# Column tiles for the sums and numerators of linear attention, with a reordered TensorE step

## The edit

The sums (`key_values`) are made by two matmuls in the place of one, each with 64 of the 128 k features as the stationary operand and with 65 moving columns (64 of v, one of ones) in the place of 128; they write the lower and the upper 64 partitions of the bank. VectorE copies the sums in two instructions, the second of which spreads the column of sums over 64 columns. The numerators and denominators get a bank each: the denominators of both heads come first, each from a 64-column stationary operand into its half of the partitions, then the numerators. ScalarE copies the denominators of both heads in one instruction, VectorE multiplies both heads in one. In TensorE's order `key_values(1)` moves from between `transpose_q(1)` and `transpose_q(2)` to ahead of `numerators(1)`, so that those two transposes follow each other. ScalarE's and VectorE's orders stay. The block of ones lies in the upper 64 columns for all tiles of v. The semaphore counts follow.

```diff
@@ -186,8 +186,7 @@
             ps_k = [pb(f"ps_k{i}") for i in range(2)]
             ps_qT = pb("ps_qT")
             ps_kv = pb("ps_kv")
-            ps_num1, ps_num0 = pb("ps_num1"), pb("ps_num0")
-            ps_num = [ps_num0, ps_num1]
+            ps_num, ps_den = pb("ps_num"), pb("ps_den")
 
             consts = sem("consts")
             phi_in = sem("phi_in")
@@ -311,7 +310,7 @@
                     if last:
                         on, par_was = before(pair, 2)
 
-                        pool.wait_ge(xo_done, 4 * (i - 1))
+                        pool.wait_ge(xo_done, 2 * (i - 1))
 
                         pool.dma_start(x_dram[2 * (on & 1) + par_was, :, on >> 1, :],
                                        xo[par_was][:, :]).then_inc(xo_stored[par_was], 16)
@@ -370,9 +369,11 @@
                         for s in range(2):
                             at = (2 * h + s) * P
                             for x in range(SPLIT):
-                                ins = nc.tensor.matmul(ps_kv[:, at:at + P], kp[mpar][:, (SPLIT - 1) * h + x, s, :],
-                                                       vv[mpar][:, SPLIT * h + x, :],
-                                                       start=(x == 0), stop=(x == SPLIT - 1))
+                                for half in (slice(0, P // 2), slice(P // 2, P)):
+                                    ins = nc.tensor.matmul(ps_kv[half, at:at + DH + 1],
+                                                           kp[mpar][:, (SPLIT - 1) * h + x, s, half],
+                                                           vv[mpar][:, SPLIT * h + x, 0:DH + 1],
+                                                           start=(x == 0), stop=(x == SPLIT - 1))
                         if h:
                             ins.then_inc(kv_done, 1)
 
@@ -385,13 +386,14 @@
 
                             pe.wait_ge(qexp_done, NC * (j + 1))
                             pe.wait_ge(kv_copied, j + 1)
-                        for h in range(2):
-
-                            wait(pe, xo_done, 4 * j + 2 * c + h - 1)
-                            at = h * SEQ + c * HS
+                        for bank, cols, free in ((ps_den, slice(DH, P), den_done), (ps_num, slice(0, DH), xo_done)):
+
+                            wait(pe, free, 2 * j + c)
                             for s in range(2):
-                                ins = nc.tensor.matmul(ps_num[h][:, 0:HS], kvs[jpar][:, 2 * h + s, :],
-                                                       eq[jpar][:, s, at:at + HS], start=(s == 0), stop=(s == 1))
+                                for h in range(2):
+                                    at = h * SEQ + c * HS
+                                    ins = nc.tensor.matmul(bank[h * DH:(h + 1) * DH, 0:HS], kvs[jpar][:, 2 * h + s, cols],
+                                                           eq[jpar][:, s, at:at + HS], start=(s == 0), stop=(s == 1))
                             ins.then_inc(num_done, 1)
 
                     if part != "end":
@@ -399,9 +401,9 @@
                         project(0)
                         project(1)
                         transpose_q(0)
+                        key_values(1)
                         numerators(1)
                         transpose_q(1)
-                        key_values(1)
                         transpose_q(2)
                         project(2)
                     if part != "begin":
@@ -453,13 +455,10 @@
                         if not (mid, last)[c]:
                             return
                         j = m if c == 0 else m - 1
-                        for h in range(2):
-                            act.wait_ge(num_done, 4 * j + 2 * c + h + 1)
-
-                            wait(act, xo_done, 4 * (j - 1) + 2 * c + 2)
-                            nc.scalar.activation(rden[c][h * DH:(h + 1) * DH, :],
-                                                 ps_num[h][(1 - h) * DH:(2 - h) * DH, 0:HS],
-                                                 ACT.Copy, bias=1e-6).then_inc(den_done, 1)
+                        act.wait_ge(num_done, 4 * j + 2 * c + 1)
+
+                        wait(act, xo_done, 2 * (j - 1) + c + 1)
+                        nc.scalar.activation(rden[c][:, :], ps_den[:, 0:HS], ACT.Copy, bias=1e-6).then_inc(den_done, 1)
 
                     now, pair_before = (load, pair, i), (mid, mp, m)
                     if part != "end":
@@ -510,25 +509,26 @@
                         dve.wait_ge(kv_done, m + 1)
 
                         wait(dve, num_done, 4 * (m - 1))
-                        nc.vector.tensor_copy(kvs[mpar].rearrange("p g w -> p (g w)"),
-                                              ps_kv[:, :]).then_inc(kv_copied, 1)
+                        sums = ps_kv[:, :].rearrange("p (g w) -> p g w", w=P)
+                        nc.vector.tensor_copy(kvs[mpar][:, :, 0:DH], sums[:, :, 0:DH])
+                        nc.vector.tensor_copy(kvs[mpar][:, :, DH:P],
+                                              sums[:, :, DH:DH + 1].to_broadcast([P, 4, DH])).then_inc(kv_copied, 1)
 
                     def normalise(c, between=lambda: None):
                         if not (mid, last)[c]:
                             between()
                             return
                         j, (jn, jpar) = (m, mp) if c == 0 else (m - 1, (n - 1, par))
-                        dve.wait_ge(den_done, 4 * j + 2 * c + 2)
+                        dve.wait_ge(den_done, 2 * j + c + 1)
                         nc.vector.reciprocal(rden[c][:, :], rden[c][:, :]).then_inc(rden_done, 1)
                         dve.wait_ge(rden_done, 2 * j + c + 1)
                         if c == 0:
 
                             wait(dve, xo_stored[jpar], 16 * jn)
                         between()
-                        for h in range(2):
-                            on = slice(h * DH, (h + 1) * DH)
-                            nc.vector.tensor_tensor(xo[jpar][on, c * HS:(c + 1) * HS], ps_num[h][on, 0:HS],
-                                                    rden[c][on, :], ALU.mult).then_inc(xo_done, 1)
+                        dve.wait_ge(num_done, 4 * j + 2 * c + 2)
+                        nc.vector.tensor_tensor(xo[jpar][:, c * HS:(c + 1) * HS], ps_num[:, 0:HS],
+                                                rden[c][:, :], ALU.mult).then_inc(xo_done, 1)
 
                     if part != "end":
                         subtract_max(0)
@@ -716,7 +716,7 @@
                             if first and f == 3:
 
                                 sp.wait_ge(num_done, 4 * PAIRS)
-                                sp.wait_ge(xo_done, 4 * PAIRS)
+                                sp.wait_ge(xo_done, 2 * PAIRS)
                                 load_x(1, 1)
                                 load_small()
                             if f == 2 and split and not first:
@@ -924,7 +924,7 @@
                         for j in range(BT):
                             if f == 0 and first and j == BT - 1:
 
-                                pe.wait_ge(xo_done, 4 * PAIRS)
+                                pe.wait_ge(xo_done, 2 * PAIRS)
                             if f == 0:
 
                                 wait(pe, (x2_act, x2_dve)[j // 2], 2 * i + j % 2 - 1)
@@ -1745,9 +1745,8 @@
     v_pad = np.zeros((pairs, p, tiles + 1, 2 * d), v.dtype)
     for t in range(tiles + 1):
         one = slice(0, half if t == first - 1 else p) if t < first else slice(half if t == first else 0, p)
-        at = 0 if t < first else d
-        v_pad[:, one, t, at:at + d] = rows[:, t if t < first else t - 1, one]
-        v_pad[:, one, t, d - at:2 * d - at] = 1.0
+        v_pad[:, one, t, 0:d] = rows[:, t if t < first else t - 1, one]
+        v_pad[:, one, t, d:2 * d] = 1.0
     w_in = np.asarray(inputs["moe_w_in"]).reshape(p, h * d // p, -1, 512).transpose(0, 2, 1, 3)
     modality = np.asarray(inputs["moe2_modality_id"]).reshape(b * s // p, p).T
     return {"qk_t": qk_t, "v_pad": v_pad.reshape(pairs, p, -1), "moe_w_in": w_in, "moe2_modality_id": modality}
```

## The computation

```python
def _attn_ref(q, k, v, w_phi):          # (8, 8, 576, 64) each; w_phi (64, 128)
    def phi(x):
        proj = np.einsum('bhsd,df->bhsf', x, w_phi)
        proj = proj - np.max(np.abs(proj), axis=-1, keepdims=True)
        return np.concatenate([np.exp(proj), np.exp(-proj)], axis=-1)
    q_p, k_p = (phi(q), phi(k))
    kv = np.einsum('bhsf,bhsd->bhfd', k_p, v)
    z = np.sum(k_p, axis=2)
    num = np.einsum('bhsf,bhfd->bhsd', q_p, kv)
    den = np.einsum('bhsf,bhf->bhs', q_p, z)[..., None] + 1e-06
    return (num / den).astype(np.float32)
```

## Where the time went without the edit

| | before |
|---|---|
| time, median of 3 runs | 1751.7 us (1749.82 to 1752.35) |
| profiled execution: time, span | 1749.79 us, 1748.2 us |
| TensorE (PE) busy | 1707.3 us, 98% |
| VectorE (DVE) busy | 1147.7 us, 66% |
| ScalarE (ACT) busy | 757.3 us, 43% |
| from 300 to 400 us of the span, in the attention: PE, DVE, ACT busy | 98.36, 88.40, 72.85 us of 100 |
| granted TensorE clock in that stretch | 1.00 |

### Profiler output for the unedited kernel

The page is one execution under the profiler, slowest core; times in us unless marked ns, Lnnn a source line. Parts: engine busy times, 40 slices in busy tenths (PEclk is TensorE's granted clock), DMA queues, the critical chain, the costliest instruction groups (busy, mean ns, idle before and its releaser), DMA issues. The chain is left out here.

```text
span 1748.2 us, 30318 instructions
## 1 busy us (share of the span) xinstructions
PE 1707.3 (98%) x9347; PEld 1432.5 (82%) x9348; DVE 1147.7 (66%) x1998; ACT 757.3 (43%) x1744; POOL 456.6 (26%) x580
## 2 busy tenths in 40 slices
PE   7999999999999999999999999999899999999996
PEld 6888888887788888888888888888688888888885
DVE  5888888887867877787787777776633333232332
ACT  5777777775444444444454544433212111111111
POOL 2222222223333232323232323220222121121211
PEclk9999999999999999999999999999899999999999
DMA  4444444434553444435363535332261133115600
GB/s 164 136 154 142 146 148 141 156 119 148 194 184 144 165 160 157 166 137 185 132 190 138 186 138 187 133 109 97 80 235 49 36 140 129 47 37 220 245 32 17
DMA packets 82829, 241.55 MB, mean 138 GB/s; under 512 B 16065, under 2 KB 16450, under 8 KB 77392
## 3 DMA queue, kind: packets, MB, share of 16 engines
q1 hardware_dynamic: 72400, 212.29, 34.9%
q0 software_dynamic: 10368, 28.53, 4.9%
HBM read 144.28 MB, written 98.65 MB: 139 GB/s over the span
## 5 line engine op out<-in xcount | busy, mean ns | idle before, releaser
L933 PE MATMUL ps_y<-weights,g_hi 128*128 128x512 f32 x1152 | 355.7, 390 | 3.7 <-DVE g_lo L1219 3.7
L816 POOL TENSOR_TENSOR e_split<-e_split 128x512 fp32r<-128x512 f32 x128 | 165.2, 1291 | 449.2 <-ACT e_split L1049 449.2
L933 PEld LDWEIGHTS ps_y<-weights,g_hi 128*128 128x128 f32 x1152 | 215.6, 188 | 51.3 <-DVE g_lo L1219 6.6
L1043 ACT ACTIVATE angle<-angle,half_pi 128x512 f32<-128x512 f32 x144 | 104.4, 725 | 304.6 <-DVE angle L1239 304.6
L933 PE MATMUL ps_y<-weights,g_lo 128*128 128x512 f32 x576 | 224.4, 390 | 0.0
L917 PE MATMUL ps_h<-x_hi,weights 128*128 128x512 f32 x640 | 213.3, 394 | 0.2 <-issue 0.2
L1532 PE MATMUL ps_out<-weights,t_hi 128*128 (+1 forms) x624 | 196.6, 396 | 2.0 <-DVE t_lo L1717 2.0
L917 PE MATMUL ps_h<-x_odd,weights 128*128 128x512 f32 x768 | 187.4, 393 | 0.0
L1516 PE MATMUL ps_hid<-weights,r_hi 128*128 (+1 forms) x624 | 172.1, 398 | 1.9 <-DVE r_lo L1688 1.5
L917 PEld LDWEIGHTS ps_h<-x_odd,weights 128*128 128x128 f32 x768 | 142.4, 188 | 29.0
L1227 DVE TENSOR_SCALAR turns<-turns 128x512 f32<-128x512 f32 x144 | 76.7, 532 | 136.3 <-ACT turns L1027 127.9
(11 more groups left out here) (215 smaller groups left out, 3139.7 us busy)
## 6 DMA issues: line engine op xcount, KB each, us to landing
expert_weights_split<-e_split SPq DMA_DIRECT2D x128, 512.0 KB, 2.6
weights<-expert_weights_split SPq DMA_DIRECT2D x40, 1024.0 KB, 6.5
e_split<-in_moe_w SPq DMA_DIRECT2D x128, 256.0 KB, 2.7
vv<-in_v_pad SPq DMA_DIRECT2D x32, 640.0 KB, 3.9
place<-in_qk_t SPq DMA_DIRECT2D x16, 576.0 KB, 5.8
qk<-in_qk_t SPq DMA_DIRECT2D x16, 576.0 KB, 5.8
x_transposed<-room POOLq DMA_DIRECT2D x32, 288.0 KB, 5.5
x_rows<-place SPq DMA_DIRECT2D x9, 1024.0 KB, 5.2
```

What stands on the lines that cost most here:

```text
L816: nc.gpsimd.tensor_tensor(e_split[f % 2][:, 1, :], e_split[f % 2][:, 1, :].bitcast(F32), e_split[f % 2][:, 0, :].bitcast(F32), ALU.subtrac ...
L933: ins = nc.tensor.matmul(ps_y[j][:, :], x, wout_s[:, f, s, :], start=(f == 0 and n == 0), stop=(f == FT - 1 and n == 2))
L1043: nc.scalar.activation(angle[f % 2][:, :], angle[f % 2][:, :], ACT.Sin, bias=half_pi[:, 0:1], scale=-1.0).then_inc(cos_done, 1)
```

## A guess before measuring

TensorE looked like the bound, with an equally long chain through ScalarE. Terms 0.39, 1.3, 1.94, 3.85, 2.04, 1.3 and 1.54 summed to 12.36 us a step against 12.32, +1 to +4 us over 32 steps: 1755 us, range 1738 to 1800.

## Measured

The edit cost 2.3% of the run time.

| | before | changed |
|---|---|---|
| time, median | 1751.62 us (1749.82 to 1752.35) | 1790.92 us (1789.33 to 1792.42) |
| ratio, 95% interval | | 1.0226 [1.0208, 1.0244]: slower by 39.3 us |
| profiled execution: time, span | 1749.79, 1748.2 us | 1792.42, 1790.7 us |
| PE, DVE, ACT busy | 1707.3, 1147.7, 757.3 us | 1690.8, 1119.8, 726.8 us |

The account below looks back on a forecast made before the run.

Parts of the forecast that it names:

- a second chain of the same length: From the second transposes, ScalarE's exp_q(1), exp_k(0), exp_q(2), then half 0 of the numerators 0.13 us behind; a 4.09 us stretch.
- a call of the sums falls to 1.3 us: In key_values, side-by-side column tiles halve a call from about 2.35 us, with some overhead to 1.3 us.
- a numerator call keeps its time: A call of the numerators stays at 1.94 to 2.04 us, having as many column passes.
- What the first head's sums save is eaten by the second head's: The second head's sums, moved ahead of numerators(1), join the path at 1.3 us and cancel the first head's saving.
- New step 12.36 us: Sum of transposes, both heads' sums, both numerator halves, ScalarE's window and projections, against 12.32 us before.
- +1 to +4 us in all: Expected change of the whole kernel's time over 32 steps.
- ScalarE's window: Second transposes to half 0 of the numerators: 4.09 us before, taken as 3.85 with one denominator copy and late third transposes gone.
- two more changes between tilings: Extra switches of TensorE's tiling in a step, which may add 0.05 us.
- TensorE idles over 2 us in the window: With the second head's sums taken out of ScalarE's window, TensorE waits there for over 2 us.
- The slow side: Loads of two column tiles run one behind the other: sums near 2.2 us, step 14.1 us, about 1808 us.
- the side that got the largest chance: The changed kernel comes out slower: chance 0.46, against 0.32 faster and 0.22 the same.
- as forecast off the path: What VectorE and ScalarE save was said to lie off the path that sets the step; no size given.

## Looking back

### Why it came out slower

The main cause of the measured 39.3 us is TensorE's clock. The reorder left TensorE with two idle gaps of 1.05 and 1.03 us in each step, and behind them the clock fell to the 1.2 GHz level for about 3.5 us in 20 of 30 steps, which made those steps 14.0 to 14.2 us long where 12.55 us is the step at full clock, some 32 us in all. Filling the gaps with matmuls whose product is thrown away kept the clock at 2.4 GHz and brought the time from 1790.9 to 1756.8 us: 34.1 of the 39.3 us. The Trainium skill, "TensorE: Matmul & The Clock Gate", Part 1, says that a monitor gates the engine's clock by how busy it has been lately, to 1.2 or 2.4 GHz; the traces agree, with granted clocks of 0.52 and 1.00 behind the gaps and with the effect of the filling. Why equal gaps drop the clock in one step and not in another stays open.

The rest, 1756.8 - 1751.6 = 5 us, goes with the longer path: 12.55 us a step at full clock against 12.32 us before, which is 7 us over 30 steps. Where 2 us of that come back was not traced. Point by point of the prediction:

- *TensorE is busy nearly all of a step, but a second chain of the same length runs through ScalarE's exponentials.* Right, and it is why less work did not make a shorter step. The end of the chain was read a little wrong: half 0 of the numerators was placed behind the last exponentials of q, while in the changed kernel the third projection waits for the first exponentials of k, whose bank of PSUM it takes over, and the numerators follow the start of that projection by 0.87 us (227.67 to 228.54). Before the change the exponentials of q ended at 209.11 us and the third projection at about 209.28, so the rows could be read either way.
- *If column tiles run side by side, a call of the sums falls to 1.3 us and a numerator call keeps its time.* Right. The second head's sums take 1.22 us (221.26 to 222.48) where they took 2.23 us (205.48 to 207.71, the start of the transposes behind them, `207.71 0.49 PE L358 MATMUL ps_qT<-ident,pm 128*128 128x128 f32 x3`). The first head's, up to the projection behind them, take 231.80 - 230.53 = 1.27 us where they took 213.60 - 211.28 = 2.32 us. Half 1 of the numerators takes 2.04 us (222.48 to 224.52) against 1.94, half 0 1.99 us (228.54 to 230.53) against 2.04. The Trainium skill, "TensorEngine Tiling (Array Packing)", Theoretical Speedup, gives up to 2x where a dimension is 64 or less. The ratio of the sums here is 1.8, with the moving columns cut from 128 to 65 as well; the numerators, tiled alike but with as many column passes as before, gained nothing.
- *What the first head's sums save is eaten by the second head's, which come onto the path.* Right: 1.05 us less for the first head's, 1.22 us more on the path for the second's. With the rest of the change kept and only these sums put back between the second and third transposes, the step is 11.38 us and the kernel takes 1719.5 us, 33 us under the kernel before, which took 1752.5 us beside it. At full clock the reorder cost 12.55 - 11.38 = 1.17 us a step, which is one call of the sums. With full-width matmuls the reorder alone gave 1847.0 us.
- *New step 12.36 us, perhaps 0.05 more, +1 to +4 us in all.* At full clock the step is 12.55 us. The largest miss of a term is ScalarE's window (second transposes to half 0 of the numerators), taken as 3.85 us and measured as 4.02. The 0.05 us for two more changes between tilings was an estimate without a row behind it: the first transposes, now ahead of column tiles, took 0.47 us for 0.39, and half 1 of the numerators, now column tiles ahead of transposes, 2.04 us for 1.94.
- *TensorE idles over 2 us in the window.* This was foreseen (1.05 + 1.03 us came), but as harmless. That is the step that failed: the sum took all durations at the clock of before, and put no price on idle time, which cost 34.1 us. The slow side was seen in loads that run one behind the other (14.1 us a step, 1808 us). Steps of 14.1 us did come, but from the clock, with the sums at 1.22 us.
- *The forecast of 1755 us* is what the chip shows without the fall of the clock (1756.8 us with the gaps filled). That the measured 1790.9 us lay inside the range of 1738 to 1800, and on the side that got the largest chance, was luck: the range was wide for another reason, and the sum itself led to +1 to +4 us.

VectorE and ScalarE had 28 and 31 us less to do, as forecast off the path; no run tried that part alone.

### What to carry to other kernels

When a busy engine and a chain through another engine are equally long, work may be cut on both but not moved from beside the chain into it: the call of the sums that filled the wait was free where it lay, and cost its full 1.2 us in front. Idle time of TensorE is not free either: two gaps of a microsecond dropped its clock here and cost another 1.6 us of the step behind them, so a reorder is judged by the gaps it opens, and useless matmuls in a gap are a quick test of whether the clock is the cause. Take changes apart: all of the change but the reorder made this kernel 1.8% faster, and the reorder turned that into 2.3% slower.

### What the hardware showed

Behind two gaps of about 1 us, 1.55 us from the end of the one to the end of the other, the clock was at half for about 3.5 us in two steps of three; with one gap of 0.80 us in every step it stayed at 1.00. Whether the second gap, the idle time in all or the length of a gap makes the difference, no run tells. At the half clock project(2) and half 0 of the numerators, 2.86 us at full clock, took 4.41 us. Two column tiles of 64, with f32 operands and 65 moving columns, passed 40 instructions in 1.22 us, where the full-width sums took 2.23 us for 20; so the two tiles' loads and matmuls did not add up to the time of the full-width ones.
